# Turning a 2304 x 512 activation between two layers: VectorE's 32 by 32 blocks and a trip over DRAM in place of TensorE transposes

### What does this kernel compute?

```python
def _moe_ref(x, w_gate, w1, w2):            # x (2304, 512), w1 (8, 512, 1024), w2 (8, 1024, 512)
    ...                                     # P (2304, 8): softmax of x @ w_gate, 8 rounds of normalisation
    for e in range(E):
        h = np.maximum(x @ w1[e], 0.0)
        ye = h @ w2[e]
        out += P[:, e:e + 1] * ye
    return out.astype(np.float32)

def _moe2_ref(x, w_in, w_out):              # w_in (512, 2048), w_out (2048, 512)
    h = x @ w_in
    g = np.maximum(0.01 * h, h)
    return (g @ w_out).astype(np.float32)

def reference(**kwargs):
    ...
    x = np.ascontiguousarray(attn_out.transpose(0, 2, 1, 3)).reshape(B * S, H * D)
    x = _moe_ref(x=x, **moe_kwargs)
    return _moe2_ref(x=x, **moe2_kwargs)
```

### Which lines change?

TensorE's transposes and ScalarE's copies are taken out. At the same two places of a unit VectorE turns the tile in blocks of 32 by 32 into one of two new buffers in SBUF (`x2_turned`). SyncE writes it to DRAM with four transfers per tile (`send_x2`), one for each 32 partitions, in pieces of 32 elements (128 bytes), placed so that the tile lies turned as a whole; it then reads it back into `xr` in one transfer (two for the seventh tile of a half), in pieces of up to 512 bytes (`fetch_x2`). These stand between the loads of weights of three granules in each half (`weights_and_x2`); VectorE takes a buffer again when the transfers of the tile two before have landed. What read `xr` after ScalarE's copy now waits for the transfers. Two more granules of VectorE's program stand unrolled.

```diff
@@ -83,6 +83,7 @@
         hs_lo = [place(f"hs_lo{u}", 4 * NU[u], f32r) for u in range(2)]
         hs_end = at[0]
         t1, t5, u2 = (place(n, NU[1]) for n in ("t1", "t5", "u2"))
+        x2_turned = [place(f"x2_turned{n}", D) for n in range(2)]
         ident = place("ident", P)
         ones = place("ones", P)
         gate = place("gate", 2 * TILES * E)
...
@@ -253,14 +255,21 @@
                 sp.dma_start(stage_down[:, :], w_down[ds(source, 1), :, :].rearrange("o p c -> p (o c)")
                              ).then_inc(down_ready, 16)
 
-            def next_weights(n, source):
+            def next_up(n, source):
 
                 sp.wait_ge(up_split, n)
                 sp.dma_start(stage_up[:, 0:4 * FG], w_up[ds(source, 1), :, :].rearrange("o p c -> p (o c)")
                              ).then_inc(up_ready, 16)
+
+            def next_down(n, source):
+
                 sp.wait_ge(down_split, n)
                 sp.dma_start(stage_down[:, :], w_down[ds(source, 1), :, :].rearrange("o p c -> p (o c)")
                              ).then_inc(down_ready, 16)
+
+            def next_weights(n, source):
+                next_up(n, source)
+                next_down(n, source)
 
             def load_qk(i, s, first=False):
                 if not first:
...
@@ -308,9 +317,49 @@
 
             with sp.Fori(2, MOE_GRANULES) as n:
                 next_weights(n, n)
-            with sp.Fori(0, MOE_GRANULES) as n:
+            def send_x2(tiles):
+                for n in tiles:
+                    sp.wait_ge(x2_tr, n + 1)
+                    to = x2_mem[n, :, :].rearrange("(r d) (k a t) -> r d k a t", d=32, k=KD, a=4)
+                    for quad in range(4):
+                        part = x2_turned[n % 2][quad * 32:quad * 32 + 32, :].rearrange("d (k r t) -> d k r t", k=KD, r=4)
+                        sp.dma_start(to[:, :, :, quad, :].rearrange("r d k t -> d k r t"), part
+                                     ).then_inc(x2_out[n % 2], 16)
+
+            def fetch_x2(tiles):
+                for n in tiles:
+                    sp.wait_ge(x2_out[n % 2], 64 * (n // 2 + 1))
+                    if n % TILES == 0:
+
+                        sp.wait_ge(x_low2, 3 * turn_of(n // TILES + 1, 1))
+                        sp.wait_ge(x_low, 4 * turn_of(n // TILES + 1, 1))
+                    src = x2_mem[n, :, :].rearrange("p (k t) -> p k t", k=KD)
+                    for half, t, cols, p0 in token_parts(n % TILES):
+                        to = xr[:, half * HALF:(half + 1) * HALF].rearrange("p (k t) -> p k t", t=S)[:, :, t:t + cols]
+                        sp.dma_start(to, src[:, :, p0:p0 + cols]).then_inc(x2_in, 16)
+
+            def weights_and_x2(m, source):
+
+                late = x2_tiles(m - 1, 1)
+                send_x2(late[1:2])
+                send_x2(x2_tiles(m, 0))
+                next_up(m + 2, source)
+                fetch_x2(late)
+                next_down(m + 2, source)
+                fetch_x2(x2_tiles(m, 0))
+                send_x2(x2_tiles(m, 1)[0:1])
+
+            with sp.Fori(0, 3) as n:
                 next_weights(n + G1, n)
-            with sp.Fori(0, FFN_GRANULES) as n:
+            for n in range(3, 6):
+                weights_and_x2(n + G1 - 2, n)
+            with sp.Fori(6, MOE_GRANULES) as n:
+                next_weights(n + G1, n)
+            with sp.Fori(0, 3) as n:
+                next_weights(n + F0, n + MOE_GRANULES)
+            for n in range(3, 6):
+                weights_and_x2(n + F0 - 2, n + MOE_GRANULES)
+            with sp.Fori(6, FFN_GRANULES) as n:
                 next_weights(n + F0, n + MOE_GRANULES)
             with sp.Fori(0, FFN_GRANULES // 2) as n:
                 next_weights(n + F1, n + MOE_GRANULES)
...
@@ -498,7 +547,7 @@
                         pool.wait_ge(o_done, ITERS)
                         pool.wait_ge(y_free, TILES * 2 * PER_EXPERT)
                     else:
-                        pool.wait_ge(x2_copied, TILES * (phase - 1))
+                        pool.wait_ge(x2_in, 16 * (TILES + 1) * (phase - 1))
                 if j in (1, 2):
                     pool.wait_ge(x_sum, 4 * turn_of(phase, u) + j)
                 a, b, op = ((a21, a22, ALU.add), (x_sums(phase, 0, u), a11, ALU.subtract),
...
@@ -601,6 +650,8 @@
                 if point == 0:
                     if k > 0:
                         act.wait_ge(a_done, 4 * k)
+                    if phase > 1 and u == 0:
+                        act.wait_ge(x2_in, 16 * (TILES + 1) * (phase - 1))
                     cast(A11, x_quarter(phase, 0, 0, u))
                     act.wait_ge(x_sum, 4 * d + 1)
                     cast(S1, x_sums(phase, 0, u))
...
@@ -637,20 +688,7 @@
                 at0 = f * 2 * NU[u] + half * NU[u]
                 return slice(at0, at0 + NU[u])
 
-            def copy_x2(n):
-
-                act.wait_ge(x2_tr, n + 1)
-                if n % TILES == 0:
-
-                    act.wait_ge(x_low2, 3 * turn_of(n // TILES + 1, 1))
-                    act.wait_ge(x_low, 4 * turn_of(n // TILES + 1, 1))
-                src = b_m[:, :].rearrange("p (k t) -> p k t", t=P)
-                for half, t, cols, p0 in token_parts(n % TILES):
-                    to = xr[:, half * HALF:(half + 1) * HALF].rearrange("p (k t) -> p k t", t=S)[:, :, t:t + cols]
-                    last = a.activation(to, src[:, :, p0:p0 + cols], ACT.Copy)
-                last.then_inc(x2_copied, 1)
-
-            def unit(k, u, x2=(), phase=None):
+            def unit(k, u, phase=None):
 
                 n = NU[u]
                 early_copies(k, u)
...
@@ -989,6 +1019,18 @@
                 dve.wait_ge(hi_done, 4 * k + n)
                 d.tensor_tensor(hs_lo[u][:, part], of[:, 0:NU[u]], hs_hi[u][:, part], ALU.subtract).then_inc(lo_done, 1)
 
+            def turn_x2(k, point):
+
+                if not isinstance(k, int):
+                    return
+                for n in x2_tiles(k // 2, k % 2)[point:point + 1]:
+                    g, tile = n // TILES, n % TILES
+                    if tile == 0:
+                        dve.wait_ge(y_free, TILES * (G1, F0)[g])
+                    if n > 1:
+                        dve.wait_ge(x2_out[n % 2], 64 * (n // 2))
+                    d.transpose(x2_turned[n % 2][:, :], acc[g][:, tile * D:(tile + 1) * D]).then_inc(x2_tr, 1)
+
             def unit(k, u, prev):
 
                 t0 = 4 if u == 0 else 0
...
@@ -1009,6 +1051,7 @@
                 firsts(2, 3)
                 lows(k, 2)
                 tile(1)
+                turn_x2(k, 0)
                 low(k, u, 1, 0, 0, b_b)
                 sum_22(k, u)
                 sum_12(k, u)
...
@@ -1022,6 +1065,7 @@
                 low(k, u, 4, 0, 1, b_a[u])
                 firsts(6, 7)
                 tile(3)
+                turn_x2(k, 1)
                 if u == 0:
                     tile(4)
                 lows(k, 1)
...
@@ -1088,9 +1134,9 @@
                 granule(n)
             with dve.Fori(PER_EXPERT + 1, G1 // 2 - 1) as j:
                 pair(j, 0)
-            for n in range(G1 - 2, G1 + 2):
+            for n in range(G1 - 2, G1 + 4):
                 granule(n)
-            with dve.Fori(G1 // 2 + 1, F0 // 2 - 1) as j:
+            with dve.Fori(G1 // 2 + 2, F0 // 2 - 1) as j:
                 pair(j, 1)
             for n in range(F0 - 2, END):
                 granule(n)
...
@@ -1229,20 +1275,6 @@
                     last = m.matmul(to[:, :], hs_lo[u][:, h], down_hi[s][:, w], start=False, stop=f == 1)
                 last.then_inc(y_done, 1)
 
-            def transpose_x2(n):
-
-                g, tile = n // TILES, n % TILES
-                if n > 0:
-
-                    pe.wait_ge(x2_copied, n)
-                if tile == 0:
-
-                    pe.wait_ge(y_free, TILES * (G1, F0)[g])
-                for kd in range(KD):
-                    c = tile * D + kd * P
-                    last = m.transpose(b_m[:, kd * P:(kd + 1) * P], acc[g][:, c:c + P], ident[:, :])
-                last.then_inc(x2_tr, 1)
-
             def column_sum(r):
                 pe.wait_ge(col_ready, r + 1)
                 m.matmul(b_m[:, COLS + r * E:COLS + (r + 1) * E], ones[:, :], col_part[:, :],
...
@@ -1396,6 +1424,7 @@
         arrays[name] = a = np.ascontiguousarray(a)
         args.append(nc.dram_tensor(name, a.shape, mb.dt.from_np(a.dtype), kind="ExternalInput").ap())
     out = nc.dram_tensor("result", (b * s, h * d), mb.dt.float32, kind="ExternalOutput").ap()
-    attention_moe_ffn(nc, *args, out, (b, h, s, d))
+    x2_mem = nc.dram_tensor("x2_mem", (2 * ((b * s + 255) // 256), 128, 512), mb.dt.float32, kind="Internal").ap()
+    attention_moe_ffn(nc, *args, out, x2_mem, (b, h, s, d))
     r = run_bass_kernel_spmd(nc, [arrays], core_ids=[0])
     return r.results[0]["result"]
```

(23 more changed lines are left out.)

### What does the profiler show before the change?

The page is one execution under the profiler, slowest core; times in us unless marked ns, Lnnn a source line. Parts: engine busy times, 40 slices in busy tenths (PEclk is TensorE's granted clock), DMA queues, the critical chain, the costliest instruction groups (busy, mean ns, idle before and its releaser), DMA issues.

```text
span 2047.8 us, 36400 instructions
## 1 busy us (share of the span) xinstructions
PE 2032.2 (99%) x12475; PEld 1815.3 (89%) x12475; DVE 1183.9 (58%) x2708; ACT 643.1 (31%) x1776; POOL 1167.4 (57%) x1451
## 2 busy tenths in 40 slices
PE   8999999999999999999999999999999999999999
PEld 6788999899999899999999999999999989998998
DVE  8876766555555555564555554554554565667666
ACT  8972222222222222233222222222222244334332
POOL 3425556555566565576555566655555575667551
PEclk9999999999999999999999999999999999999999
DMA  5311111111111111111111111111111111111211
GB/s 178 119 66 42 42 42 41 51 41 51 41 41 41 51 41 51 41 37 47 42 52 41 51 41 41 41 51 41 51 41 41 41 41 52 42 52 56 73 42 47
DMA packets 31311, 104.86 MB, mean 51 GB/s; under 512 B 3968, under 2 KB 4480, under 8 KB 31232
## 3 DMA queue, kind: packets, MB, share of 16 engines
q1 hardware_dynamic: 31232, 103.84, 15.1%
HBM read 99.11 MB, written 4.72 MB: 51 GB/s over the span
## 4 chain that ended last, share of the span: by engine, by line
PE 95%; DVE 2%; POOL 1%; ACT 1%; issue 1%; DMA 0%; SPq 0%; ACTq 0%; DVEq 0%; POOLq 0%
PE bank L1227 16%; PE bank L1228 16%; PE bank L1229 16%; PE bank L1205 14%; PE bank L1208 14%; PE bank L1207 14%; PE bank L1146 1%; PE bank L1124 1%; PE bank L1116 1%; PE bank L1159 1%; ACT sc L541 1%; DVE sc L792 1%; POOL up_lo L369 0%; DVE sc L776 0%; PE bank L1243 0%
## 5 line engine op out<-in xcount | busy, mean ns | idle before, releaser
L876 DVE SCALAR_TENSOR_TENSOR acc<-bank,gate,acc 128x512 f32<-128x512 f32 x495 | 371.6, 751 | 573.8 <-PE bank L1229 573.8
L1205 PE MATMUL bank<-x_hi,up_hi 128*128 128x256 f32 (+1 forms) x2240 | 663.3, 296 | 2.0 <-POOL up_lo L369 1.9
L1208 PE MATMUL bank<-x_hi,up_lo 128*128 128x256 f32 (+1 forms) x2240 | 662.9, 296 | 0.0
L1207 PE MATMUL bank<-x_lo,up_hi 128*128 128x256 f32 (+1 forms) x2240 | 662.3, 296 | 0.0
L1228 PE MATMUL bank<-down_lo,hs_hi 128*128 128x512 f32 x1440 | 568.0, 394 | 0.0
L1227 PE MATMUL bank<-down_hi,hs_hi 128*128 128x512 f32 x1440 | 567.5, 394 | 0.4 <-DVE hs_lo L990 0.4
L1229 PE MATMUL bank<-down_hi,hs_lo 128*128 128x512 f32 x1440 | 560.3, 389 | 0.0
L1205 PEld LDWEIGHTS bank<-x_hi,up_hi 128*128 128x128 f32 x2240 | 423.9, 189 | 30.0 <-POOL up_lo L369 2.7
L1207 PEld LDWEIGHTS bank<-x_lo,up_hi 128*128 128x128 f32 x2240 | 423.9, 189 | 23.6
L1208 PEld LDWEIGHTS bank<-x_hi,up_lo 128*128 128x128 f32 x2240 | 423.8, 189 | 0.0
L369 POOL TENSOR_TENSOR up_lo<-stage_up,up_hi 128x256 fp32r<-128x256 f32 x546 | 384.7, 742 | 6.3
(11 more groups left out here) (118 smaller groups left out, 1823.1 us busy)
## 6 DMA issues: line engine op xcount, KB each, us to landing
stage_up<-w_up SPq DMA_DIRECT2D x80, 512.0 KB, 3.4
stage_down<-w_down SPq DMA_DIRECT2D x80, 512.0 KB, 3.4
qk<-qk SPq DMA_DIRECT2D x15, 608.0 KB, 3.8
v_nat<-v SPq DMA_DIRECT2D x16, 320.0 KB, 2.9
result<-acc SPq DMA_DIRECT2D x16, 256.0 KB, 2.6
result<-acc SPq DMA_DIRECT2D x4, 128.0 KB, 3.0
qk<-qk SPq DMA_DIRECT2D x2, 128.0 KB, 2.1
qk<-qk SPq DMA_DIRECT2D x1, 192.0 KB, 2.5
```

The source lines that it names most:

```text
L876: last = d.scalar_tensor_tensor(out=to, in0=y[:, :], scalar=share(g, tile, e), in1=to, op0=ALU.mult, op1=ALU.add)
L1205: m.matmul(to[:, 0:n], up_hi[s][:, w], x_hi[u][:, x], start=first and c == 0, stop=False, skip_group_check=True)
L1207: m.matmul(to[:, 0:n], up_hi[s][:, w], x_lo[u][:, x], start=False, stop=False, skip_group_check=True)
L1208: last = m.matmul(to[:, 0:n], up_lo[s][:, w], x_hi[u][:, x], start=False, stop=c == 1, skip_group_check=True)
```

### How long did it take before?

| | before |
|---|---|
| time, median of 3 runs | 2050.38 us |
| time of the profiled execution | 2049.61 us |
| its span in the profile | 2047.8 us |
| TensorE matmul busy | 2032.2 us (99%) |
| VectorE busy | 1183.9 us (58%) |
| ScalarE busy | 643.1 us (31%) |
| GpSimd busy | 1167.4 us (57%) |
| transfers' share of the 16 DMA engines, main queue | 15.1% |
| chain that ended last, TensorE's share | 95% |
| granted TensorE clock | 0.999 |
| TensorE's transposes (line 1243) | 72, 922.6 to 1734.0 us |

### What happened to the run time?

The edit hardly moved the run time (-0.36%).

| | before | after |
|---|---|---|
| median, 7 runs each beside each other | 2050.38 us (2049.13 to 2051.40) | 2042.65 us (2042.17 to 2043.49) |
| ratio to before | | 0.9964, 95% interval 0.9955 to 0.9973 |
| profiled execution, its span | 2049.61, 2047.8 us | 2042.95, 2041.2 us |

A forecast was written before the change was run, and what follows sets the result against it. The prediction took TensorE to bound the kernel where the change acts: 2050.4 us less 7.8 us for 18 tiles' transposes is 2042.6, plus about 1 us for short stalls, forecast 2043.5 us, range 2040 to 2064.

The forecast's parts named there:

- TensorE is the bound, so only its work counts: Where the change acts, TensorE is busy all of every 24 us granule; only its work or a new stall moves the end.
- ScalarE's copies and the waits for them were beside the path: ScalarE's copies of the transposed tiles and their waits were said to be off the path, so removing them gives nothing.
- VectorE's turns of about 0.7 us fit into its idle 1.05 us: On VectorE, 18 turns of 128x512, about 0.7 us each, fit its 1.05 us idle before the first place's sum.
- The queue just fits: SyncE's queue: about 2.8 us issue per tile's four transfers, landing in about 5 us, a tile every 6 us, two buffers.
- A late load of weights is absorbed: Weight loads wait some 3 us for VectorE's second turn, and for the queue; GpSimd, a granule ahead, absorbs some microseconds.
- About 1 us for short stalls: Added to the sum: about 1 us for short stalls of VectorE that reach TensorE.
- The other side, small writes of 8 us a tile that stall VectorE's buffers: 128-byte DRAM writes take 8 us a tile or more; some 15 us stall per group give 2072 us; slower: chance 0.27.

### Why was the prediction right?

The measured change is 7.73 us, and its main cause is that TensorE no longer does 72 transposes: put back alone, with the new route left in place, they brought the kernel from 2042.65 to 2050.26 us, where it took 2050.38 us before. The prediction's sum was 18 tiles x 0.43 us = 7.8 us off TensorE, which gives 2042.6 us.

- *TensorE is the bound, so only its work counts.* Right. A granule with four tiles went from 25.35 to 23.60 us, the length of one without any. The cost was read rightly because it was taken between starts of matmuls (0.55 us, less the usual 0.12): the transposes' own 0.27 us each would have given 19.6 us, two and a half times too much, since matmuls overlap. With half of the transposes put back, the kernel took 2046.65 us, so their cost goes with their number.
- *ScalarE's copies and the waits for them were beside the path.* Right. With 18 copies put back on ScalarE the kernel took 2042.06 us. The waits are refuted as a cause by the transposes put back without them, which brought the whole time back.
- *VectorE's turns of about 0.7 us fit into its idle 1.05 us.* The duration was right, 0.70 us, and so was the outcome, but the room was misread. Of the 1.05 us, 0.43 us were VectorE waiting while TensorE transposed, and the change takes these away: with the turning left out altogether VectorE stood idle 0.35 us in units of four tiles, and 0.61 us in those of five, before the sum that TensorE needs from it. The turn is longer than that, and in units of four tiles it delays the sum by 0.16 us. No wait of TensorE follows, because TensorE needs the sum only somewhat later; the prediction didn't count on this, so in this step luck had a part. With one more turn at each place the kernel took 2044.90 us, with two more 2051.13 us, so the room was for not much more than one. The Trainium skill (VectorE: DVE Perf Modes, The three transpose paths) says that VectorE turns 32 by 32 blocks only. Its section Rules for kernel authors gives a 128 by 128 transpose to TensorE, or to the DMA's transpose where the result can't go to PSUM; by that rule the tile would have stayed on TensorE. Here VectorE's blocks and a transfer together took no time of the kernel, because the question was not which is shorter but whose time is free: with the turning left out altogether the kernel took 2042.27 us.
- *The queue just fits.* Right in the result. The estimate was 2.8 us of issue and 5 us to landing per tile. Measured were 4 x 0.63 = 2.5 us of issue, and 2.2 us from an issue to its landing (median), so about 4.1 us from the first issue to the last landing (3 x 0.63 + 2.2), against a tile every 5.9 us. Right behind loads and reads back a landing took up to 5.7 us, and still VectorE never waited for a buffer.
- *A late load of weights is absorbed.* Right. SyncE's load came 6.9 us later in one granule (957.49 against 950.64 us). With the loads behind all other transfers the kernel took 2042.55 us.
- *About 1 us for short stalls.* This term was too large: the profile shows no stall of TensorE from the new route, and the term is why the forecast of 2043.5 us lies above the measured 2042.65.
- *The other side, small writes of 8 us a tile that stall VectorE's buffers.* The mechanism is real, and its size was what was in doubt. With every tile written twice the kernel took 2057.49 us: VectorE waited up to 5.8 us for a buffer, TensorE up to 5.2 us for the sum behind it, and the clock was at its lower level for the matmuls after it. The same bytes in as many transfers, but in long rows, left the time at 2042.82 us, so it is the 128-byte pieces that press. The change stays clear of this, but by less than one more such writing per tile.

What stays open: what one more turn at each place costs. The medians say 2.3 us, with runs that spread over 4.0 us; the profiled execution shows 1.4 us. Whether the new route as a whole costs 0.4 us or nothing can't be told either: the difference is less than the spread of the runs.

### What carries over to other kernels?

Where one engine is the bound, price what is taken off it by the spacing of starts around it, and ask of the new route only whether it stays hidden: on every engine and queue that it uses, compare the time per item with the time between items, and the wait for its buffer with what stands behind that wait. Idle time seen before a change may belong to the very work that is taken out: here 0.43 of 1.05 us did. Then measure the margin by doubling one part at a time, and the floor by leaving the work out; here the floor lay 0.4 us below the change, so that any more work on this route would be lost. When a tile is scattered in pieces of 128 bytes, choose the transfers by their count first, since an issue took some 0.6 us whether it had 128 pieces or 512: sixteen short ones straight to their place cost 65.9 us more than four and a reading back.

### What did the runs show of the hardware?

- The time of an issue on SyncE's queue hardly went with its number of pieces: 0.60 us for 128 pieces of 128 bytes, 0.63 us for 512, against 0.43 us for 32 partitions of 2 KB rows (medians). It went with what was issued just ahead as well: a load of weights took 0.33 us by itself (median), 0.62 us right behind the small pieces and 0.42 us right behind the long rows.
- Two stalls of TensorE, 5.2 and 4.4 us, cost about half as much again, 2.2 and 2.8 us, because behind them the granted clock stood at 0.50 for 4.8 and 6.1 us of matmuls, those of 512 columns 0.43 us apart in place of 0.23.
- A short stall costs more than its wait in the profile: where TensorE's wait was listed as 0.48 us, the starts of its matmuls were 0.74 us late.
- The change brought 48,576 more packets, 36,864 of them writes of 128 bytes to DRAM. In the first half they raised the DMA engines' share from 0.13 to 0.37 between 900 and 1000 us, and a granule of TensorE's kept its 23.60 us.
